# Attention operands split two steps ahead, sums of x on VectorE, and decayed queries from a load of their own

**Profiler page.** How to read it: one execution, slowest core, us unless ns; L and a number is a source line. 1 busy time by engine, 2 the same in 40 slices (tenths; PEclk the granted TensorE clock), 3 DMA queues, 4 the chain that set the end, 5 groups by cost and what they waited for, 6 DMA issues and landing times.

```text
span 1088.3 us, 15153 instructions
## 1 busy us (share of the span) xinstructions
PE 999.5 (92%) x5370; PEld 855.0 (79%) x5370; DVE 573.8 (53%) x1006; ACT 517.3 (48%) x946; POOL 217.8 (20%) x204
## 2 busy tenths in 40 slices
PE   6748888887888899999999899999999999999998
PEld 3436677677668899999999788888888888888886
DVE  4897767768777664434444465244244245235233
ACT  3544544554555453424344456355356346346246
POOL 6752214314413663121221100000000000000000
PEclk9879998998999999999999999999999999999999
DMA  7432342432412441312134702112112012012000
GB/s 224 150 132 85 120 146 82 132 117 87 127 49 105 157 141 58 117 58 102 59 116 132 252 34 78 39 39 78 38 39 87 29 39 89 27 53 83 20 20 29
DMA packets 65243, 97.07 MB, mean 89 GB/s; under 512 B 6048, under 2 KB 39072, under 8 KB 65184
## 3 DMA queue, kind: packets, MB, share of 16 engines
q1 hardware_dynamic: 60864, 82.15, 22.9%
q0 software_dynamic: 3744, 13.63, 3.6%
q10 hardware_dynamic: 576, 0.53, 0.2%
HBM read 64.83 MB, written 31.46 MB: 88 GB/s over the span
## 4 chain that ended last, share of the span: by engine, by line
PE 73%; DVE 12%; issue 7%; ACT 3%; POOL 2%; DMA 1%; SPq 1%; DVEq 0%; POOLq 0%; ACTq 0%
PE psum L304 15%; PE psum L306 14%; PE psum L305 14%; PE psum L713 8%; PE psum L716 8%; PE psum L715 8%; DVE xo_lo L1190 3%; DVE kq_lo L1087 2%; PE psum L765 2%; PE psum L672 2%; DVE state L1102 1%; PE psum L662 1%; DVE t_raw L1162 1%; PE psum L651 1%; DVE probs L1080 1%
## 5 line engine op out<-in xcount | busy, mean ns | idle before, releaser
L713 PE MATMUL psum<-xo_hi,w_hi 128*128 128x384 f32 x560 | 200.6, 358 | 23.4 <-DVE psum L1203 11.9
L716 PE MATMUL psum<-xo_hi,w_lo 128*128 128x384 f32 x560 | 193.6, 346 | 0.0
L715 PE MATMUL psum<-xo_lo,w_hi 128*128 128x384 f32 x560 | 193.3, 345 | 0.0
L713 PEld LDWEIGHTS psum<-xo_hi,w_hi 128*128 128x128 f32 x560 | 110.1, 197 | 29.7 <-DVE psum L1203 12.9
L304 PE MATMUL psum<-act_hi,w_out_hi 128*128 128x512 f32 x288 | 115.1, 400 | 3.4 <-DVE act_lo L1195 3.4
L306 PE MATMUL psum<-act_hi,w_out_lo 128*128 128x512 f32 x288 | 113.1, 393 | 0.0
L305 PE MATMUL psum<-act_lo,w_out_hi 128*128 128x512 f32 x288 | 112.8, 392 | 0.0
L715 PEld LDWEIGHTS psum<-xo_lo,w_hi 128*128 128x128 f32 x560 | 110.1, 197 | 0.7 <-issue 0.3
L716 PEld LDWEIGHTS psum<-xo_hi,w_lo 128*128 128x128 f32 x560 | 109.6, 196 | 0.0
L580 POOL TENSOR_TENSOR act_buf<-c,silu 128x384 f32<-128x384 f32 x48 | 61.4, 1279 | 228.8 <-ACT silu L939 227.6
L556 POOL TENSOR_TENSOR q_dec<-kq_buf,q_decay_t 64x384 f32<-64x384 f32 x64 | 75.2, 1175 | 107.4 <-PE psum L672 94.6
(11 more groups left out here) (107 smaller groups left out, 1990.7 us busy)
## 6 DMA issues: line engine op xcount, KB each, us to landing
act_dram<-act_buf SPq DMA_DIRECT2D x48, 384.0 KB, 2.7
act_raw<-act_dram SPq DMA_DIRECT2D x72, 256.0 KB, 2.7
w_raw<-weights POOLq DMA_DIRECT2D x26, 512.0 KB, 5.3
kq_buf<-k_t SPq DMA_DIRECT2D x32, 192.0 KB, 2.5
kq_buf<-q_t SPq DMA_DIRECT2D x64, 96.0 KB, 2.9
x_dram<-x_tile SPq DMA_DIRECT2D x4, 1536.0 KB, 5.2
x_tile<-x_dram SPq DMA_DIRECT2D x4, 1536.0 KB, 6.6
out<-out_buf SPq DMA_DIRECT2D x24, 256.0 KB, 2.0
```

The source lines that it names most:

```text
L713: pe.matmul(dst, hi[:, cols], xo_hi[:, i, kc, :], start=i in (P1, P7) and kc == 0, stop=False, skip_group_check=True)
L715: pe.matmul(dst, hi[:, cols], xo_lo[:, i, kc, :], start=False, stop=False, skip_group_check=True)
L716: mm = pe.matmul(dst, lo[:, cols], xo_hi[:, i, kc, :], start=False, stop=kc == HK - 1, skip_group_check=True)
```

**Starting point.**

| | before |
|---|---|
| median of 3 runs | 1090.99 us |
| the profiled execution's own time | 1090.09 us, span 1088.3 us |
| TensorE (PE) busy | 999.5 us, 92% |
| VectorE (DVE) busy | 573.8 us, 53% |
| ScalarE (ACT) busy | 517.3 us, 48% |
| GpSimd (POOL) busy | 217.8 us, 20% |
| GpSimd, decayed queries (64 instructions) | 75.2 us, 1175 ns each |
| TensorE busy, 0 to 80 us | 49.4 us, mean granted clock 0.85 |
| TensorE busy, 570 to 1088 us | 510.3 of 518 us |

**Reference program.**

```python
# q, k, v: (4, 8, 768, 64)
for t in range(S):                     # attention with a decaying state, per head
    state = gamma * state + outer(k[:, :, t], v[:, :, t])
    y[:, :, t] = scale * q[:, :, t] @ state
x = y as (3072 tokens, 512)
xn = x / sqrt(mean(x * x) + 1e-6) * rms_g
h1 = silu(xn @ w_gate) * (xn @ w_val)  # d_ff = 1536
x2 = h1 @ w_out                        # (3072, 512)
h = x2 @ w_in                          # (3072, 1024)
solu = h * softmax(h)
out = (layer_norm(solu) * g_ln) @ w_out2
```

**Patch.** Four things change together.

- In windows 0 to 2 the key and query halves of chunk ch+2, not ch+1, are made in step ch.
- The difference P7 of x moves from GpSimd to VectorE, and the four of them (P7, P5, P6, P4) are placed at points that are further apart; in the first stage the low half of P7 is made ahead of the sum P4.
- The decayed queries are loaded compactly into their own buffer (8 more loads for each batch, on SyncE's queue) and scaled in place, in one instruction of 128 partitions in place of two of 64, and one step later.
- In the first stage the splits of weight blocks 2 and 3 (all but the last half of block 3 stood in the loop, that one behind it) move into window 0, block 3's sums too, and the first ones stand a step or two later. Block 2 is prepared in (0, 0), block 3 in (0, 1), block 4 in (0, 2).

The diff, whole but for the file's head and the declarations of semaphores:

```diff
@@ -106,19 +106,22 @@
         return PRODUCTS * (len(features(m)) - 1)
 
 
+    FIRST_STEP, LAST_STEP = 3, 20
+    T_ORDER = (P7, P5, P6, P4)
+    T_AT = ((LAST_STEP + 8, LAST_STEP + 9, LAST_STEP + 11, LAST_STEP + 12), (27, 28, 31, 34))
+
     DOUBLES = (6, 8, 10, 12, 14, 16, 18, 19)
-    FIRST_STEP, LAST_STEP = 3, 20
     ENTRIES = [g for g in range(FIRST_STEP, LAST_STEP + 1) for _ in range(2 if g in DOUBLES else 1)]
     assert len(ENTRIES) == BC + 2
     STEPS = {g: [ch - 1 for ch, at in enumerate(ENTRIES) if at == g] for g in set(ENTRIES)}
 
     SUM_AT, ROOT_AT, INVERT_AT, SCALE_AT = 14, 14, 15, (16, 17)
-    HI_AT_0 = {10: (0, 0), 11: (0, 1), 14: (1, 0), 15: (1, 1), 20: (2, 0), 21: (2, 1), 23: (3, 0), 24: (3, 1)}
-    LO_AT_0 = {11: (0, 0), 12: (0, 1), 15: (1, 0), 16: (1, 1), 21: (2, 0), 22: (2, 1), 24: (3, 0)}
+    HI_AT_0 = {11: (0, 0), 12: (0, 1), 16: (1, 0), 17: (1, 1)}
+    LO_AT_0 = {12: (0, 0), 13: (0, 1), 18: (1, 0), 19: (1, 1)}
     PARTS_HI_0, PARTS_LO_0 = (19, 20), (20, 21)
 
-    GV_PREP = {(0, 0): 4, (3, 0): 5, (3, 1): 6, (3, 2): 7, (3, 3): 8, (4, 0): 9, (4, 1): 10, (4, 2): 11}
-    GV_LOAD = {(1, 0): 5, (1, 1): 6, (3, 1): 7, (3, 2): 8, (3, 3): 9, (3, 4): 10, (4, 1): 11}
+    GV_PREP = {(0, 0): 2, (0, 1): 3, (0, 2): 4, (3, 0): 5, (3, 1): 6, (3, 2): 7, (3, 3): 8, (4, 0): 9, (4, 1): 10, (4, 2): 11}
+    GV_LOAD = {(0, 1): 4, (1, 0): 5, (1, 1): 6, (3, 1): 7, (3, 2): 8, (3, 3): 9, (3, 4): 10, (4, 1): 11}
     WO_PREP = {(2, 2): 0, (2, 5): 1, (3, 2): 2, (4, 2): 3, (5, 2): 4, (6, 2): 5}
     WO_LOW = {(2, 3): 0, (2, 6): 1, (3, 3): 2, (4, 3): 3, (5, 3): 4, (6, 3): 5}
     WO_LOAD = {(0, 3): (0, 1, 2), (3, 1): (3, 4), (4, 1): (5,)}
...
@@ -415,12 +418,21 @@
                 load_kq(b, r)
                 load_kv(sp, b, r)
 
+            def load_qd(b, r):
+                tokens = slice(r // NP * HC * P, (r // NP + 1) * HC * P)
+                sp.dma_start(q_dec[:, r % 2, :, :].rearrange("p c n -> p (c n)"),
+                             row(q_t[:, :, tokens], b * NP + r % NP)).then_inc(qd_loaded[r % 2], DMA)
+
             def attention_step(b, ch):
                 if ch < 1 or (ch - 1) % HC < HC - 1:
                     return
 
                 r, q, _, _ = run_of(ch - 1)
                 sp.wait_ge(y_copied, b * BC + ch)
+                if r + 2 < RUNS:
+                    load_qd(b, r + 2)
+                elif b + 1 < B:
+                    load_qd(b + 1, r + 2 - RUNS)
                 if r + AHEAD < RUNS:
                     load_run(b, r + AHEAD)
                 elif b + 1 < B:
@@ -466,9 +478,10 @@
                         load_act(0, k)
 
             load_kq(0, 0)
-            load_kq(0, 1)
             load_consts(sp, 1, CONSTS_1)
-            load_kv(sp, 0, 1)
+            load_qd(0, 0)
+            load_run(0, 1)
+            load_qd(0, 1)
             load_run(0, 2)
             load_consts(sp, 2, CONSTS_2)
             for ch in range(BC + 1):
@@ -546,31 +559,19 @@
 
             def decay_q(b, r):
 
-                s, n = run_slot(b, r), b * RUNS + r
-                kq_is_loaded(pool, b, r)
-                at_least(pool, y_done, (n - 1) * HC)
-                for h in range(2):
-
-                    pool.wait_ge(*last)
-                    rows = slice(h * HD, (h + 1) * HD)
-                    pool.tensor_tensor(q_dec[rows, r % 2, :, :],
-                                       kq_buf[rows, s, :, (h + 1) * P:(h + 2) * P],
-                                       q_decay_t[rows, r % NP:r % NP + 1, :].to_broadcast([HD, HC, P]),
-                                       ALU.mult).then_inc(q_decayed, 1)
-                    last[:] = q_decayed, 2 * n + h + 1
+                n = b * RUNS + r
+                pool.wait_ge(qd_loaded[r % 2], DMA * (n // 2 + 1))
+                pool.wait_ge(*last)
+                pool.tensor_tensor(q_dec[:, r % 2, :, :], q_dec[:, r % 2, :, :],
+                                   q_decay_t[:, r % NP:r % NP + 1, :].to_broadcast([P, HC, P]),
+                                   ALU.mult).then_inc(q_decayed, 1)
+                last[:] = q_decayed, n + 1
 
             def attention_step(b, ch):
                 if ch == -1:
                     decay_q(b, 0)
-                elif ch >= 0 and (ch + 2) % HC == 0 and (ch + 2) // HC < RUNS:
-                    decay_q(b, (ch + 2) // HC)
-
-            def make_t3(m):
-
-                x_is_ready(pool, m)
-                pool.wait_ge(*last)
-                pool.tensor_tensor(block_of(P7), x_tile[:, HK:KC, TB:S], x_tile[:, 0:HK, TB:S], ALU.subtract).then_inc(t3_made, 1)
-                last[:] = t3_made, m + 1
+                elif ch >= 0 and (ch + 1) % HC == 0 and (ch + 1) // HC < RUNS:
+                    decay_q(b, (ch + 1) // HC)
 
             def second_act(n):
                 pool.wait_ge(silu2_ready, n + 1)
@@ -584,35 +585,29 @@
                 n, g = first_quad(m) + j, j * PRODUCTS + i
                 if i == 0 and n > 0:
                     second_act(n - 1)
-                if m < WINDOWS - 1 and g == (LAST_STEP + 7 if m < B - 1 else last_point(m) - 8):
-                    make_t3(m + 1)
                 if i == 0 and (m, j) in GV_LOAD:
                     load_gv(GV_LOAD[m, j])
-                if i == 1 and (m, j) in GV_PREP and m > 0:
+                if i == 1 and (m, j) in GV_PREP and (m, j) != (0, 0):
                     sum_gv(GV_PREP[m, j])
                 if m == WINDOWS - 1 and (j, i) in WO_LOAD:
                     for k in WO_LOAD[j, i]:
                         load_weights(WO_PIECE + k)
 
+            load_gv(0)
             decay_q(0, 0)
-            load_gv(0)
+            load_gv(1)
             decay_q(0, 1)
-            load_gv(1)
             decay_q(0, 2)
+            sum_gv(0)
             decay_q(0, 3)
-            sum_gv(0)
             decay_q(0, 4)
             sum_gv(1)
+            decay_q(0, 5)
             load_gv(2)
-            decay_q(0, 5)
             decay_q(0, 6)
+            decay_q(0, 7)
             load_gv(3)
             sum_gv(2)
-            decay_q(0, 7)
-            sum_gv(3)
-            load_gv(4)
-            make_t3(0)
-            sum_gv(4)
             windows(attention_step, point)
             second_act(QUADS - 1)
             for m in range(WI2_PIECE, PIECES):
@@ -665,7 +660,7 @@
                                    skip_group_check=True)
                 if c > 0:
                     if i == 0 or c == 1:
-                        pe.wait_ge(q_decayed, 2 * (b * RUNS + r + 1))
+                        pe.wait_ge(q_decayed, b * RUNS + r + 1)
 
                     before = ch - 1 if i else ch - 1 - (NP - 1) * HC
                     pe.wait_ge(state_ready, 2 * (b * BKV + states_before(before) + 1))
@@ -694,7 +689,7 @@
                     sum_squares(2 * (m + 1) + 1)
                 if j == 0:
                     pe.wait_ge(xo_lo_ready, PRODUCTS * m + CONVERTED[i])
-                if i == 0 and m % B == 0:
+                if i == 0 and m in (0, B):
                     pe.wait_ge(gv_lo_ready, 2 * (f + 1))
                 if i == P1:
                     at_least(pe, silu1_ready, n)
@@ -867,8 +862,10 @@
             def attention_step(b, ch):
                 if 0 <= ch < BC and ch % HC == 0:
                     decay_k(b, ch // HC)
-                if b > 0 and ch + 1 < BC:
-                    kq_high(b, ch + 1)
+                if b > 0 and ch == -1:
+                    kq_high(b, 0)
+                if b > 0 and ch + 2 < BC:
+                    kq_high(b, ch + 2)
                 if ch > 0:
                     r, q, i, _ = run_of(ch - 1)
                     if ch == 1 and b > 0:
@@ -895,10 +892,8 @@
             def operand_high(m, k):
 
                 p = TO_CONVERT[k]
-                if p in (P5, P6, P4):
-                    act.wait_ge(t_made, 3 * m + {P5: 1, P6: 2, P4: 3}[p])
-                elif p == P7:
-                    act.wait_ge(t3_made, m + 1)
+                if p in T_ORDER:
+                    act.wait_ge(t_made, 4 * m + T_ORDER.index(p) + 1)
                 elif m == 0 and p != P3:
                     act.wait_ge(xn_ready, KC)
                 else:
@@ -942,8 +937,8 @@
                     operand_high(m + 1, k)
                 if m > 0 and g < 2:
                     operand_high(m, 5 + g)
-                if (m, j) in GV_PREP and i in ((2, 3) if m == 0 else (4, 5)):
-                    gv_high(GV_PREP[m, j], i % 2 if m else i - 2)
+                if (m, j) in GV_PREP and i in (4, 5):
+                    gv_high(GV_PREP[m, j], i - 4)
                 if m == WINDOWS - 1 and (j, i) in WO_PREP:
                     act.wait_ge(xo_lo_ready, PRODUCTS * WINDOWS)
                     act.wait_ge(product_done, PRODUCTS * (first_quad(m) + FB - FA))
@@ -1134,8 +1129,10 @@
                     mask_scores(b, ch)
                 if ch > 0 and run_of(ch - 1)[3] < KVS:
                     update_state(b, ch - 1)
-                if b > 0 and ch + 1 < BC:
-                    kq_low(b, ch + 1)
```

(34 more changed lines are left out.)

**Estimate beforehand.** TensorE was taken to bound the kernel, busy 999.5 of 1088.3 us, with order and latency limiting the first 370 us. The terms 17 + 3 + 4 - 2 gave 22 us less: 1069 us, range 1057 to 1082.

**Outcome.** The edit saved 3.8% of the run time.

The changed kernel takes 1050.75 us (median of 4 runs, 1048.81 to 1051.49), against 1090.8 us before (4 runs, 1089.23 to 1095.46): ratio 0.9623, interval 0.9591 to 0.9656, 40 us less. The ratios of the experiments are to runs of the kernel before taken with them, whose medians were 1091.6 us for the first four experiments and 1093.6 us for the other two.

The account below looks back on a forecast made before the run.

Parts of the forecast that it names:

- splitting keys and queries two steps ahead: Attention steps sharing a point: low half ready a step earlier; about 17 of 35.7 us of waits come back.
- the end of the first stage: Sums of x's halves: GpSimd quiet and second product's operand split before the last sum; about 3 us come back.
- TensorE's waits for product sums: L1203, 14.8 us of waits, partly following GpSimd's difference; spread on VectorE, about 4 us of them go.
- the moved weight blocks: Splits from first stage to first window's attention: free 1 to 2 us at stage's end, cost as much or more there.
- the extra loads of queries: At the start: 6.3 MB more loaded, adding about 1 us.
- GpSimd's 2.63 us difference: At the product sums: it holds GpSimd's multiplies up; spread on VectorE it costs about 1 us a window.
- The risk that didn't come: Attention: VectorE holds each of 72 steps up by 0.4 us, 29 us against 22, giving 1098 us; chance of slower 0.02.

Follow-up runs that it names:

- the first four experiments: Kernel before with splits two steps ahead: 1070.97 us; changed kernel without them: 1084.19; kernel before with four x sums on VectorE, spread: 1086.32; with spreading alone: 1085.06.
- the other two: Kernel before with splits two steps ahead and x sums on VectorE, spread: 1061.96 us; changed kernel with decayed queries made as before: 1056.11 us.

**Why the direction was right and the size wrong.**

The forecast was 1069 us (1057 to 1082), 22 us less. It was a sum of four amounts: 17 from splitting keys and queries two steps ahead, 3 from the end of the first stage, 4 from TensorE's waits for product sums, and 2 lost to the moved weight blocks and the extra loads of queries. The kernel became 40 us faster, 1050.75 us, outside the range.

**The main cause.** Keys and queries split two steps ahead took away the wait of the second of two attention steps that share one point of a window: its low half is made a step earlier and no longer stands behind the first step's mask and state on VectorE. Alone it takes the kernel before to 1071.0 us (20.6 less), and without it the whole rest of the change reaches 1084.2 us (33.4 more than with it). The wait for that low half fell from 35.7 to 4.2 us. This step was forecast with the right mechanism at 17 us, and alone it was nearly that size.

**The step that failed: weights and queries, put at 2 us lost.** Built up in order, first the splits two steps ahead, then the four sums (differences) of x on VectorE at their new points, then the moved weight blocks, then the queries' own load, the medians are 1071.0, 1062.0, 1056.1 and 1050.75 us. The last two parts together win 11.2 us, 5.9 and 5.4 (by the ratios 9.4, as 5.1 and 4.3), though each of the two by itself isn't clear of the noise. This share holds in that order. Taken off last, the splits two steps ahead are worth 33.4 us where 17 were forecast, and all the rest 7 where 5 were; what lies between the two accounts is what the parts win only together, for which the forecast had no term.

The forecast counted VectorE's 2 us for each weight block and held that they only change place. What it left out is GpSimd: its sums and decays stood beside VectorE's work on two operands at the first stage's end, where everything waits for VectorE. In the kernel before, VectorE took 14.6 us there from the scaling of x to the last low half, with splits and sums alone 13.2, and with the weight blocks out of the stage 10.3; the 4.3 us between the first and the last are what the forecast had put at 3. The first stretch, up to window 0's second block, fell from 94.4 to 85.3 us with the weight blocks, while window 0 paid 2.3. Not all of it was there to be won before: with the difference P7 off GpSimd its decays had come to stand beside the scaling of x, which took 4.42 us, and moving the weight blocks brought it back to the 2.21 us of the kernel before.

The extra loads did cost the start more than the 1 us forecast, 4.1 us by the traces; but the attention stretches won 11.2 us, which the forecast had at nothing. In one of them the decays on GpSimd, of 128 partitions in one instruction (1.4 us there) in place of two of 64 (2.8 to 3.2 us), left VectorE's five low halves beside them 1.1 us shorter; for the rest this is argued and not shown. The page "SBUF — State Buffer" of the Trainium skill (section "Who interferes with whom") says that a VectorE instruction with two SBUF inputs contends with a GpSimd instruction that reads SBUF. The traces agree: a sum of two blocks of x took 2.43 us beside GpSimd and 0.95 us alone, and the masks, with one input in PSUM, took 0.36 to 0.43 us wherever they stood in the kernel before.

**The waits for product sums: place right, size wrong in both directions.** In the passage from one window to the next (the seam) three sums of x stood ahead of a product sum that TensorE waited for. The 4 us forecast were 17 us at the seams themselves (the wait itself fell from 14.8 to 2.3 us, the stretches from 12.0 to 7.9 us each at three, and from 12.5 to 7.9 at a fourth place, in window 3), of which 7.5 and 2.3 us were lost again in the attention blocks and in window 3; with the splits two steps ahead in place the medians differ by 9.0 us, against the 7 of this term and the first stage's end. GpSimd's 2.63 us difference, which the forecast named as the cause, was only a small part: with only the places changed and the difference left on GpSimd the seams were 8.3 us, and 9.2 at the fourth place. The 3 us at the first stage's end hardly came with the sums (14.6 to 13.2 us there), only with GpSimd's load gone from beside them.

**What all the terms lacked: the clock.** The forecast counted waits as lost time and nothing more. After the seam's stop of 2.75 us TensorE's products took 0.52 us each in place of 0.33 for 3.65 us more. Of the whole 40.3 us of span, 12.8 are the same 5370 products in less busy time. It also explains in large part why the splits two steps ahead are worth more with the rest than alone: alone they cut TensorE's busy time by 1.3 us (999.5 to 998.2), but with the rest in place by 11.2 (997.9 to 986.7), about 10 of the 15 us by which their effect on the span grew (17.9 to 32.9 us). These are single traces, but the mean granted clock over all runs goes the same way: 0.968 before and 0.966 with the splits alone, 0.973 with all but the splits and 0.979 with everything. Adding the other parts to the splits one by one, the busy time came down step by step, 998.2, 996.0, 990.3 and 986.7 us. That the stops themselves lower the clock is read from the traces; no run changed a stop and nothing else.

**The risk that didn't come.** VectorE was to hold up every step once sums and weight splits stood ahead of its masks. In the stretch of 90 us before it did the same 65 us of work in 79 us after, and TensorE's waits for masks came to 4.6 us in all.

**What to carry to other kernels.**

Where two steps of a pipeline share a slot, as here, an operand made one step ahead can come too late; try two, and look at that first, since with short stops left elsewhere it may show only part of its worth (20.6 us alone here, 33.4 with the rest). Price a stop of TensorE like those here (2.75 and 3.3 us) together with the busy time of the products behind it, read from rows with their granted clock, and expect that fixes for such stops can be worth more together than one by one. Count an engine that isn't on the critical path (GpSimd here, at 20% busy) by what runs beside it, at the places where everything waits for that neighbour. And when work is taken off such an engine, look at what it does next and beside whom.

**What the runs showed of the hardware.**

- With queries as before, a stop of 3.3 us in window 1's first block went with a granted clock that fell in the stop's last microsecond and was 0.84 over the block; with the whole change the stop at the same place was 2.1 us and the clock 1.00. A stop of 2.75 us at a seam was followed by products of 0.52 us at a clock of 0.53. Each is from one trace.
- Four scalings of x (two SBUF tensor inputs) took 4.42 us beside GpSimd's decays and 2.21 us with GpSimd idle, and GpSimd's own pairs of decays took 2.51 and 2.37 us there against 2.08 us in quieter places: both sides pay.
- With two more 192 KB loads ahead in SyncE's queue, and the order of the others changed with them, VectorE's wait for the last constant went from 4.3 to 7.7 us: that constant took 7.2 us from issue to landing in place of 4.5, although each of the two loads was issued in 0.43 us.
